# Attention stage of a transformer-like kernel: q and k laid out by channel on the host, band blocks of 32 queries by 40 keys, pooling of q and k on VectorE

**Profiler page.** One profiled execution on the slowest core, in us unless ns is written; L12 is line 12 of the kernel. 1 busy time (PEld: TensorE's weight loads), 2 busy tenths in 40 slices (PEclk: granted clock), 3 DMA queues, 4 the chain that ended last, 5 costly groups with the idle time before them and its releaser, 6 DMA issues.

```text
span 850.3 us, 17504 instructions
## 1 busy us (share of the span) xinstructions
PE 813.9 (96%) x5514; PEld 700.7 (82%) x5515; DVE 405.9 (48%) x765; ACT 304.5 (36%) x661; POOL 455.5 (54%) x481
## 2 busy tenths in 40 slices
PE   5999998499999999999999999999999999999995
PEld 5778776478888888888789999989989989998985
DVE  4888886755545554555452333333333232233221
ACT  4676765022343223332233323223324233323221
POOL 6999997279888467865555214214224223213222
PEclk9999999599999999999999999999999999999998
DMA  7889974376766446654441002002002001000000
GB/s 172 215 207 225 220 183 110 69 237 213 223 198 198 129 150 208 191 164 139 133 162 38 1 1 75 1 0 76 1 1 75 0 0 42 32 0 25 12 1 38
DMA packets 108455, 88.51 MB, mean 104 GB/s; under 512 B 66368, under 2 KB 80192, under 8 KB 108416
## 3 DMA queue, kind: packets, MB, share of 16 engines
q10 hardware_dynamic: 23040, 41.95, 16.0%
q1 hardware_dynamic: 81936, 34.67, 15.7%
q0 software_dynamic: 3440, 11.38, 4.1%
HBM read 72.87 MB, written 15.10 MB: 103 GB/s over the span
## 4 chain that ended last, share of the span: by engine, by line
PE 85%; POOL 7%; DVE 3%; issue 2%; DMA 1%; ACT 1%; SPq 0%; ACTq 0%; DVEq 0%; POOLq 0%
PE tp L1386 11%; PE tp L1388 11%; PE tp L1387 11%; PE pt L1388 5%; PE pt L1387 5%; PE pt L1386 5%; POOL wts L523 4%; PE xo L1386 4%; PE xo L1388 4%; PE xo L1387 4%; PE sc L1387 3%; PE sc L1388 3%; PE sc L1386 3%; PE sc L1214 2%; POOL xg L611 2%
## 5 line engine op out<-in xcount | busy, mean ns | idle before, releaser
L646 POOL TENSOR_TENSOR act_s<-act_f,act_s 128x384 fp32r<-128x384 f32 x96 | 97.4, 1018 | 278.0 <-ACT act_s L858 277.9
L523 POOL TENSOR_TENSOR wts<-stage,wts 128x512 fp32r<-128x512 f32 x144 | 185.0, 1306 | 66.3 <-ACT wts L735 65.3
L735 ACT CAST wts<-stage 128x512 fp32r<-128x512 f32 x144 | 88.8, 621 | 197.4 <-DMA stage<-in_moe_w 99.4
L1386 PE MATMUL tp<-x2T,wts 128*128 128x384 f32 x384 | 130.7, 340 | 0.0
L856 ACT ACTIVATE clamped<-clamped,mhalf 128x384 f32<-128x384 f32 x96 | 59.2, 617 | 198.1 <-DVE clamped L1162 198.1
L1388 PE MATMUL tp<-x2T,wts 128*128 128x384 f32 x384 | 128.8, 336 | 0.0
L1387 PE MATMUL tp<-x2T,wts 128*128 128x384 f32 x384 | 128.7, 335 | 0.0
L1162 DVE TENSOR_SCALAR clamped<-tp 128x384 f32<-128x384 f32 x96 | 53.5, 557 | 149.4 <-PE tp L1388 149.4
L1166 DVE SCALAR_TENSOR_TENSOR act_f<-tp,clamped 128x384 f32<-128x384 f32 x96 | 53.5, 558 | 66.3 <-ACT clamped L856 66.3
L1388 PE MATMUL pt<-wts,act_s 128*128 128x512 f32 x192 | 75.3, 392 | 0.0
L1387 PE MATMUL pt<-wts,act_s 128*128 128x512 f32 x192 | 75.1, 391 | 0.0
(11 more groups left out here) (204 smaller groups left out, 1463.5 us busy)
## 6 DMA issues: line engine op xcount, KB each, us to landing
stage<-in_moe_w ACTq DMA_DIRECT2D x128, 256.0 KB, 3.1
y_rows<-xg SPq DMA_DIRECT2D x21, 260.0 KB, 3.4
x<-y_rows SPq DMA_DIRECT2D x6, 780.0 KB, 4.4
qn<-in_q SPq DMA_DIRECT2D x32, 144.0 KB, 3.7
kn<-in_k SPq DMA_DIRECT2D x32, 144.0 KB, 4.6
v<-in_v SPq DMA_DIRECT2D x16, 288.0 KB
x_nat<-xb SPq DMA_DIRECT2D x16, 288.0 KB, 3.2
stage<-in_moe_w_in ACTq DMA_DIRECT2D x16, 256.0 KB, 2.8
```

The source lines that it names most:

```text
L523: pool.tensor_tensor(wts[:, par, 1, cols], stage[:, n % STG, :], wts[:, par, 0, cols], ALU.subtract).then_inc(lo_done, 1)
L646: pool.tensor_tensor(act_s[f % 4][:, 1, :], act_f[f % 4][:], act_s[f % 4][:, 0, :], ALU.subtract).then_inc(act_lo, 1)
L735: act.copy(wts[:, par, 0, n * CH:(n + 1) * CH], stage[:, n % STG, :]).then_inc(hi_done, 1)
L1386: pe.matmul(o, stationary(0), moving(0), start=start, stop=False)
```

**Timings so far.**

| | before |
|---|---|
| median of 3 runs | 851.41 us (850.39 to 853.34) |
| the profiled execution's own time (its span) | 850.3 us |
| TensorE busy, matmul (weight load) | 813.9 us, 96% (700.7 us, 82%) |
| VectorE, ScalarE, GpSimd busy | 405.9, 304.5, 455.5 us |
| chain that ended last, TensorE's share | 85% |
| packets moved by DMA; of them under 512 B | 108455; 66368 |

**Computes.**

```python
B, H, S, D = 4, 8, 576, 64
q_d, k_d, v_d = (t.reshape(B, H, S // 4, 4, D).mean(axis=3) for t in (q, k, v))
out_up = np.repeat(sm_attn(q_d, k_d, v_d), 4, axis=2)      # softmax attention, scale 1/8
mask = np.abs(pos[:, None] - pos[None, :]) < 4
scores = np.where(mask, scale * np.matmul(q, k.transpose(0, 1, 3, 2)), -1e9)
attn = softmax(scores)
x = out_up + np.matmul(attn, v)                            # (B, H, S, D) -> rows (2304, 512)
x = moe(x, w_gate, w1, w2)                                 # best of 8 experts, 512 -> 1024 -> 512
return g(x @ w_in) @ w_out                                 # 512 -> 2048 -> 512
```

**Change tried.** The host lays q and k out by channel, two heads per load, with 4 columns of zeros behind k; v comes as padded windows of 40 rows. TensorE no longer turns q and k, and ScalarE no longer copies them. The band has 18 blocks of 32 queries by 40 keys per head. A column of blocks holds two of them, so that scores of a head pair fill 128 partitions with 9 columns of 40; two such columns, each padded to 64, share one transpose of 128 by 128. VectorE pools q and k in one reduction, GpSimd none. Mask, maximum, exponential, sum and normalization become one instruction each where there were two. The x_cols buffer is doubled, and the gate's product comes after the values of the next pair.

```diff
-BQ = 64
-NB = S // BQ
-W = 72
-FIRST = 5
-LB = 3
+BQ = 32
+NB = S // (2 * BQ)
+W = BQ + 2 * FACTOR
+WS = 64
+NU = (NB + 1) // 2
...
-        def turn_qk(m, par, k2):
-            pe.wait_ge(qk_loaded[par], 64 * (k2 + 1))
...
-                    e = pe.transpose(tr[u][:, i * TQ:(i + 1) * TQ], (qn, kn)[t // NT][par][:, t % NT, :], ident[0:TQ, 0:TQ])
...
+        def local_scores(m, par, k2):
+            hold(pe, qk_loaded[par], 16 * (k2 + 1))
+            if not (isinstance(m, int) and m < 2):
+                hold(pe, band_done, m - 1)
+            for t in range(NB):
+                for g in range(2):
+                    for hh in range(2):
+                        at = BQ * (2 * t + g)
+                        e = pe.matmul(sc[par][BQ * (2 * hh + g):BQ * (2 * hh + g) + BQ, t * W:(t + 1) * W], qT[par][D * hh:D * hh + D, at:at + BQ],
+                                      kT[par][D * hh:D * hh + D, at:at + W], start=True, stop=True)
+            e.then_inc(sc_full, 1)
...
+        def turn_block(into, par, u):
+            return pe.transpose(into, prob[par][:, 2 * u:2 * u + 2, :].rearrange("p t w -> p (t w)"), ident[:])
+
+        def turn_local(m, par):
+            pe.wait_ge(norm_done, m + 1)
+            if not (isinstance(m, int) and m == 0):
+                pe.wait_ge(rows_evac, 2 * m - 1)
+            for u in range(NU - 1):
+                e = turn_block(tr[0][:, u * P:(u + 1) * P], par, u)
+            e.then_inc(lt_full, 1)
...
+            turn_block(tr[1][:, 0:P], par, NU - 1)
...
+            for u in range(NU):
+                if u == NU - 1:
+                    hold(pe, pooled_turned, 2 * m + 1)
+                for g in range(2):
+                    for e in range(2 if u < NU - 1 else 1):
+                        for hh in range(2):
+                            keys, col = slice(WS * e, WS * e + W), 2 * D * u + D * hh + BQ * g
+                            pe.matmul(xo[e][D * hh:D * hh + D, 2 * BQ * u + BQ * g:2 * BQ * u + BQ * g + BQ], vw[par][keys, u, g, D * hh:D * hh + D],
+                                      probT[keys, col:col + BQ], start=True, stop=True)
...
+        def pool_qk(m, par, k2):
+            dve.wait_ge(qk_loaded[par], 16 * (k2 + 1))
+            dve.tensor_reduce(qkd[par][:, :, 0:G], qk[par][:].rearrange("c (a s) -> c a s", a=2)[:, :, 0:S].rearrange("c a (g r) -> c a g r", r=FACTOR),
+                              AX, ALU.add).then_inc(pooled_qk, 1)
...
-        def take_qk(m, par):
-            for u in range(3):
-                act.wait_ge(tp_full, 3 * m + u + 1)
-                act.copy(qk[par][:, LQ * TQ * u:LQ * TQ * (u + 1)], tr[u][:, 0:LQ * TQ]).then_inc(tp_evac, 1)
...
-        def pool_q(m, par):
...
+        def pair(m, i, half_batches, left):
+            if left >= 2:
+                local_scores(m + 2, i % 2, half_batches + (i + 2) // 2)
+            turn_local(m, i % 2)
...
+            turn_pooled(m, i % 2)
+            if i > 0:
+                turn_rows(m - 1, (i + 1) % 2)
+            if left >= 2:
+                pooled_scores(m + 2, i % 2)
             local_values(m, i % 2, half_batches + i // 2)
             pooled_values(m, i % 2)
+            if i > 0:
+                gate_logits(m - 1, (i + 1) % 2, i - 1)
```

More of the change, by code:

```diff
@@ L40 @@
 HT = NT // 2
-BQ = 64
-NB = S // BQ
-W = 72
-FIRST = 5
-LB = 3
+BQ = 32
[3 more added lines that the diff above has]
+NU = (NB + 1) // 2
+HALF = (NU, NB - NU)
+KAT = S + FACTOR
 CQ = 48
+QW = 64
 PC = G // CQ
-LQ = 2 * NT // 3
 EPS = 1e-9
@@ L74 @@
 LG_AT = 256
+PV_AT = 320
 PER = 4
@@ L128, in write_program @@
     at[0] = phase - 2 * NCH * CH * 4
-    qn = [sb(f"qn{i}", [TQ, NT, 2 * D]) for i in range(2)]
-    kn = [sb(f"kn{i}", [TQ, NT, 2 * D]) for i in range(2)]
-    vw = [sb(f"vw{i}", [W, NB, 2 * D]) for i in range(2)]
+    qk = [sb(f"qk{i}", [P, 2 * KAT]) for i in range(2)]
+    qT, kT = [t[:, 0:S] for t in qk], [t[:, S:] for t in qk]
+    qkd = [sb(f"qkd{i}", [P, 2, G + QW - CQ]) for i in range(2)]
+    qd, kd = [t[:, 0, :] for t in qkd], [t[:, 1, 0:G] for t in qkd]
+    vw = [sb(f"vw{i}", [P, NU, 2, 2 * D]) for i in range(2)]
     v4 = [sb(f"v4{i}", [GH, 4, FACTOR, D]) for i in range(2)]
@@ L134, in write_program @@
     vd = [sb(f"vd{i}", [GH, 4, D]) for i in range(2)]
[L135 to L140, removed]
-    pool_prob = [sb(f"pool_prob{i}", [P, PC, G]) for i in range(2)]
[L142 to L145, removed]
+    prob = [sb(f"prob{i}", [P, 2 * NU, WS]) for i in range(2)]
+    pool_prob = [sb(f"pool_prob{i}", [P, PC, G]) for i in range(2)]
+    turned = sb("turned", [P, NU * P + 2 * PC * P])
+    probT = turned[:, 0:NU * P]
+    pool_probT = [turned[0:GH, (NU + PC * kc) * P:(NU + PC * kc + PC) * P] for kc in range(2)]
+    pool_cols = sb("pool_cols", [P, 2 * NU, BQ // 2])
+    x_cols = [sb(f"x_cols{i}", [P, 2 * NU * 2 * BQ]) for i in range(2)]
     nmax = [sb(f"nmax{i}", [P, NB]) for i in range(2)]
@@ L266, in write_program @@
     mask_ready = sem("mask_ready")
[L267 to L271, removed]
+    clear_done = sem("clear_done")
+    pooled_qk = sem("pooled_qk")
     sc_full = sem("sc_full")
@@ L374, in _, with load_qk, load_v, load_v4 @@
             sp.sem_inc(x_stored[j], 16)
[L376 to L402, removed]
+        def load_qk(n, par):
+            sp.dma_start(qk[par][:], qk_in[bass.ds(n, 1), :, :].rearrange("o p s -> (o p) s")).then_inc(qk_loaded[par], 16)
+        def load_v(n, par):
+            for e in range(2):
+                sp.dma_start(vw[par][WS * e:WS * e + W, 0:HALF[e], :, :].rearrange("w u g c -> w (u g c)"),
+                             v_in[bass.ds(n, 1), e, :, 0:HALF[e] * 2 * 2 * D].rearrange("o w c -> (o w) c")).then_inc(v_loaded[par], 16)
+        def load_v4(n, par):
+            sp.dma_start(v4[par][:].rearrange("p c r d -> p (c r d)"),
+                         v4_in[bass.ds(n, 1), :, :].rearrange("o p c -> (o p) c")).then_inc(v4_loaded[par], 16)
+        def next_qk(n, par):
+            hold(sp, sc_full, n - 1)
+            hold(sp, pooled_qk, n - 1)
+            load_qk(n, par)
+        def next_v4(n, par):
+            hold(sp, vd_step, n - 1)
+            load_v4(n, par)
+        def next_v(n, par):
+            hold(sp, pool_full, n - 1)
+            load_v(n, par)
         def store_rows(b, j):
@@ L407, in store_rows, with pair @@
                          xb[:, :, j, :]).then_inc(x_stored[j], 16)
-        def pair(m, i, left):
-            if left >= 2:
[L411 to L418, removed]
+        def pair(m, i, left, rows_of=None):
+            if left >= 4:
+                next_qk(m + 4, i % 2)
+            if left >= 3:
+                next_v4(m + 3, (i + 1) % 2)
+            if rows_of is not None:
+                store_rows(rows_of, i - 1)
+            if left >= 2:
+                next_v(m + 2, i % 2)
+        load_qk(0, 0)
+        load_qk(1, 1)
+        load_v4(0, 0)
+        load_v(0, 0)
+        load_v4(1, 1)
+        sp.dma_start(gate_w[:], w_gate).then_inc(wg_loaded, 16)
+        next_qk(2, 0)
+        load_v(1, 1)
+        next_qk(3, 1)
+        next_v4(2, 0)
         pair(0, 0, 4)
@@ L422, in _ @@
             for i in range(1, 5):
-                pair(4 * b + i, i, 4)
-                store_rows(b, i - 1)
+                pair(4 * b + i, i, 4, b)
         for i in range(1, 5):
-            pair(4 * (B - 2) + i, i, 8 - i - 1)
-            store_rows(B - 2, i - 1)
+            pair(4 * (B - 2) + i, i, 8 - i - 1, B - 2)
         for i in range(1, 4):
-            pair(4 * (B - 1) + i, i, 3 - i)
-            store_rows(B - 1, i - 1)
+            pair(4 * (B - 1) + i, i, 3 - i, B - 1)
         store_rows(B - 1, PAIRS - 1)
@@ L481, in _ @@
                            pattern=[[-1, P]], channel_multiplier=1).then_inc(consts_ready, 1)
[L483 to L490, removed]
-        pool.wait_ge(consts_ready, 7)
[L492 to L495, removed]
+        pool.wait_ge(consts_ready, 3)
+        for quarter in range(4):
+            part = mask[BQ * quarter:BQ * quarter + BQ, 1, :]
+            pool.affine_select(out=part, in_=part, compare_op=ALU.is_ge, fill=-MASKED, base=-1,
+                               pattern=[[1, W]], channel_multiplier=-1).then_inc(consts_ready, 1)
+        pool.wait_ge(consts_ready, 7)
+        for quarter in range(4):
+            part = mask[BQ * quarter:BQ * quarter + BQ, 1, :]
+            pool.affine_select(out=part, in_=part, compare_op=ALU.is_ge, fill=-MASKED, base=2 * FACTOR - 1,
+                               pattern=[[-1, W]], channel_multiplier=1).then_inc(consts_ready, 1)
+        pool.wait_ge(consts_ready, 11)
         pool.memset(mhalf[:], -0.5).then_inc(tables_const, 1)
@@ L563, in pool_v, with pair @@
                 pool.tensor_tensor(vd[par][:], v2[:, :, 0, :], v2[:, :, 1, :], ALU.add).then_inc(vd_done, 1)
-        def pool_q(m, par):
[L566 to L576, removed]
+        def pair(m, i, k2, left, chunks=None):
             if left >= 1:
                 pool_v(m + 1, (i + 1) % 2, k2, 0)
```

(257 more changed lines are left out.)

174 lines of the change are left out of this document (51 added, 123 removed).

**Predicted.** TensorE was taken to bound the attention stage: 1.2 + 0.6 - 1.3 us, plus 0.2 us of waits, cuts a pair from 8.23 to 7.5 us. Some 14 pairs give 10 us, with the start 12 us: 839.5 us, between 828 and 854.

**Outcome.** New time over old: 1.0122, so slower.

The changed kernel is slower. Its median over 4 runs is 864.28 us (855.27 to 868.36), that of the kernel before over 4 runs beside it 850.98 us (850.39 to 853.34), which is 1.6% apart; the ratio of the two is put at 1.0122, with a 95% interval of 1.0092 to 1.0152. One run of the changed kernel, that of 868.36 us, is left out of the ratio as disturbed, but not of the median. The profile is of the run of 855.27 us, with a span of 853.4 us, so the traces show only 3.1 us of the 13.3 us between the medians.

A forecast was written before the change was run, and what follows sets the result against it.

The forecast's parts named there:

- the other engines fit below it: Attention-stage pair: GpSimd loses q's pooling, more than 1 us, and VectorE lands near 6.7 us, both under TensorE.
- TensorE's sum of durations: Attention-stage pair on TensorE: 8.23 us less about 0.5 us of work and some 0.2 us of waits, 7.5 us.
- Removed work: TensorE, per pair: q and k transposes save about 1.2 us, band transposes falling from nine to five save 0.6 us.
- the start: Kernel start: transposes and copies of q and k leave the path to the first scores, about 3 us saved.
- The price of small products: TensorE score and value products, doubled in number and halved in size: 1.9 us each, 1.3 us more together per pair.
- the strongest way to lose: TensorE small records stay at 33 ns: products 4.8 us, pair 8.7 us, kernel near 855 us; slower had chance 0.12.

**Why the prediction was wrong.**

The prediction said 839.5 us, range 828 to 854, and faster with a chance of 0.80. The kernel took 864.3 us, where the kernel before took 851.0: slower by 1.2%, with an interval of 0.9 to 1.5%, and by 1.6% between the medians.

**The step that failed** was "the other engines fit below it": TensorE's sum of durations, 7.5 us, was taken for the length of a pair (the turn in which each engine works on two heads), because every other engine's busy time was smaller. Busy times are not a bound when two engines take turns. The change also moved GpSimd's work on a weight chunk from the end of its turn to a place ahead of the normalization. There it waits for ScalarE's cast, which is the last work of ScalarE's turn, and that turn begins with the exponentials of what GpSimd subtracts at the end of its own. So the two engines wait for each other once per pair, a ring that takes 8.55 us, while no engine is busy for more than 6.31 us. This is the main cause, and it is shown from three sides. The kernel before with that move alone took 868.4 us where it took 850.7, with a pair of 9.80 us instead of 8.23. The changed kernel with the move undone ran a pair in 6.45 us, and its fastest run was 831.3 us. With TensorE's loop written as two pairs run six times instead of four pairs run three times, the chunk ahead of the normalization gave 858.2 us and the chunk at the end of the turn 834.8 us, the latter 1.7% faster than the kernel before. The change moved the line, and the prediction has no word on it; a walk along the program order of GpSimd and ScalarE would have met the circle before any run.

**Removed work: right.** The prediction had the transposes of q and k, their copies and four of nine band transposes off TensorE. They are, and the first output rows are turned 3.7 us earlier, where about 3 us were forecast for the start. Its busy times were on the high side: VectorE was put near 6.7 us a pair and took 5.46, TensorE took 6.31.

**The price of small products: mis-sized, on the safe side.** 26 ns were taken for each record of 40 and of 32 columns, 3.8 us a pair, from a line through the 33 ns at 64 columns and 61 ns at 144. Measured in a pair at full clock, 72 records of 40 columns (the scores) went from 73.78 to 74.57 us, 11 ns each, and 72 of 32 columns (the values) from 71.34 to 72.65 us, 18 ns each: 2.1 us together, less than the 2.5 us of the large ones. The line itself gives 22 ns at 32 columns, near the 18, and 25 at 40, more than twice the 11. It was drawn through one placement only: the old products and the new values lie in two blocks of output partitions, the new scores in four. The Trainium skill, "TensorE: Matmul & The Clock Gate", Part 3 (Packing small matmuls), says that products in different 32 by 32 tiles of the array run at the same time; the 11 ns for four blocks against the 18 ns for two agree with that, though the two groups differ in the shape of their weights too, and no run changed the placement alone. So the strongest way to lose that the prediction named, 33 ns for each small record, played no part; the kernel lost in a way that had no sentence there.

**A second loss that it did not have: TensorE's supply of instructions.** Twice as many products in the same loop make its body longer, 1,496 records of matmul and weight load where there were 1,048. In the first pass of the profiled run TensorE stops for 1.89, 1.09 and 1.73 us inside runs of like products, where the kernel before shows no such wait, and the four pairs of that pass took 3.9 us more than before. The eight pairs behind them, where such waits are gone, took 3.3 us more: that is the ring's pair against the old one, with what the lowered clock adds. With 15 more transposes in each pair, 1,616 records, TensorE stood still for 8.08 and 6.89 us on its way back to the head of the loop, and the kernel took 875.6 us; 9 packets of instructions moved in its second pass, where the changed kernel moved none from 58 to 125 us, its second and third. With a body of half the length and the chunk ahead of the normalization the kernel took 858.2 us, ratio 1.0104 against 1.0122, which is no gain beyond the intervals. With the chunk at the end of the turn the halved body gave 829.8 to 838.5 us in four runs, the full one 831.3 and 839.8 in two and 856.0 and 857.9 in two; as no trace shows one of the last two, what made them slow is open. The Trainium skill, "Runtime: NRT & Kernel Launch", section Instruction fetch mechanics, gives TensorE 2048 instructions of its own memory, filled in blocks of 256 instructions or 16 KiB, and says that a taken branch whose target isn't in the current window of two pages must wait for a fetch. The trace agrees on the size of a block (26 packets, 0.43 MB) and, with 1,616 records, on the kind of wait. On the window the measurement decides: bodies of 1,048 and 1,496 records, far more than two pages of 256, came back to their head in at most 0.20 us.

**The clock: an effect, and small.** TensorE stood idle 2.24 us in the ring, and behind such a wait the granted clock was 0.53 from 79.3 to 82.7 us, close to the 1.2 GHz level, where it was 1.00 in the 2.0 us from 71.3. The prediction took it as full throughout. Pairs with a lowered clock took 8.6 to 9.0 us beside the 8.55 at full. With TensorE's loop of two pairs and idle transposes in the wait, the clock was 1.00 from 60 to 125 us and two pairs still took 8.82 and 8.56 us; the kernel took 856.5 us, where the loop of two pairs alone had 858.2.

What stays open: the profile is of the run of 855.3 us, and no profile caught one of the runs of 863 to 868 us of the changed kernel, so 10 of the 13.3 us between the medians have no trace. That those runs have more waits for instructions is one reading; it fits the narrower scatter with the loop of two pairs (854.6 to 860.6 us), but the intervals of the two ratios, 1.0092 to 1.0152 and 1.0081 to 1.0127, overlap. Other readings, such as DMA traffic, were not tried. Nor was it tried why the expert stages behind the routing took 2.5 us less than before.

**What to carry to other kernels.**

Ahead of a change that moves work within the turn of an engine, walk the circle of waits between each two engines in their program order and add it up: an engine's last work that another waits for early, and the reverse, make a period that no busy time shows. When a change multiplies the number of small instructions in a loop, count the length of the body as well as the time of the instructions; waits inside a run of like products with no releaser, and packets on the instruction queue in later passes of the loop, are its mark. A rate for small products holds for the placement it was measured in.

**What the runs showed that was not expected.**

- Products of 40 columns from 32-column weights, four blocks of output partitions in turn, took 11 ns a record; products of 32 columns from 64-column weights, two blocks, 18 ns; before, 72 columns in two blocks took 36 ns.
- A return to the head of a loop of 1,616 matmul and weight-load records cost TensorE 8.08 and 6.89 us, with packets of instructions moving. At 1,496 records it cost at most 0.20 us and at 1,048 nothing that the profile shows. With 748 records and a branch in the body it cost 0.6 to 1.2 us at most returns, without a packet.
- Moving one GpSimd instruction of 1.27 us within its turn made a pair of the old kernel 1.57 us longer (8.23 to 9.80 us), with the same work for every engine.
